# Attention steps on two batches of 64 tokens in quarter arrays, and the product of r and its decay on GpSimd

**Trace summary.** How to read it: one execution, slowest core, us unless ns; L and a number is a source line. 1 busy time by engine, 2 the same in 40 slices (tenths; PEclk the granted TensorE clock), 3 DMA queues, 4 the chain that set the end, 5 groups by cost and what they waited for, 6 DMA issues and landing times.

```text
span 844.7 us, 17496 instructions
## 1 busy us (share of the span) xinstructions
PE 791.2 (94%) x6242; PEld 754.6 (89%) x6242; DVE 590.7 (70%) x1125; ACT 354.2 (42%) x783; POOL 290.9 (34%) x305
## 2 busy tenths in 40 slices
PE   5999999239999999999999999999999999999996
PEld 4999987128899999999999999999999999999996
DVE  7999998787688658756866676677667766873211
ACT  4888886014434333423352334234423432343332
POOL 4344442002455313611351245035403531362133
PEclk9999999559999999999999999999999999999998
DMA  8566661024223101300230032012201210131000
GB/s 303 204 239 229 232 236 62 19 79 154 71 76 103 53 0 50 121 35 0 74 102 28 0 107 88 9 50 72 83 0 50 88 67 0 50 102 54 1 1 29
DMA packets 22407, 70.15 MB, mean 83 GB/s; under 512 B 2912, under 2 KB 9312, under 8 KB 22368
## 3 DMA queue, kind: packets, MB, share of 16 engines
q1 hardware_dynamic: 19296, 60.18, 20.5%
q0 software_dynamic: 3072, 9.44, 3.4%
HBM read 60.17 MB, written 9.44 MB: 82 GB/s over the span
## 4 chain that ended last, share of the span: by engine, by line
PE 73%; DVE 6%; issue 1%; POOL 1%; DMA 0%; ACT 0%; POOLq 0%; DVEq 0%; ACTq 0%
PE ps L1082 24%; PE ps L1086 23%; PE ps L1083 23%; PE ps L1043 1%; DVE at_q L844 1%; PE ps L1074 1%; DVE at_q L933 1%; PE ps L1065 0%; DMA rows<-x_rows,gather_ids 0%; DVE got L902 0%; POOL out L744 0%; POOL act_lo L730 0%; POOL w_out_lo L708 0%; DVE slot_add L905 0%; DVE cuts L841 0%
## 5 line engine op out<-in xcount | busy, mean ns | idle before, releaser
L730 POOL TENSOR_TENSOR act_lo<-gate,act_hi 128x384 fp32r<-128x384 f32 x128 | 152.7, 1193 | 348.4 <-ACT act_hi L799 348.1
L794 ACT ACTIVATE gate<-ps,three 128x384 f32<-128x384 f32 x128 | 74.5, 582 | 229.3 <-PE ps L1086 184.6
L1000 DVE SCALAR_TENSOR_TENSOR gate<-gate,ps 128x384 f32<-128x384 f32 x128 | 70.5, 552 | 95.8 <-ACT gate L794 93.1
L1082 PE MATMUL ps<-yT_hi,w_in_hi 128*128 128x384 f32 x384 | 133.4, 347 | 0.8 <-DVE gate L1000 0.8
L1082 PE MATMUL ps<-w_out_hi,act_hi 128*128 128x384 f32 x384 | 129.8, 338 | 0.0
L1083 PE MATMUL ps<-yT_hi,w_in_lo 128*128 128x384 f32 x384 | 129.4, 337 | 0.0
L1083 PE MATMUL ps<-w_out_lo,act_hi 128*128 128x384 f32 x384 | 128.5, 335 | 0.0
L1086 PE MATMUL ps<-yT_lo,w_in_hi 128*128 128x384 f32 x384 | 88.5, 338 | 0.0
L1086 PE MATMUL ps<-w_out_hi,act_lo 128*128 128x384 f32 x384 | 88.2, 337 | 0.1
L780 ACT ACTIVATE act_hi<-ps 128x384 fp32r<-128x384 f32 x64 | 31.5, 492 | 134.1 <-PE ps L1086 133.1
L984 DVE SCALAR_TENSOR_TENSOR act_lo<-ps,act_hi 128x384 fp32r<-128x384 f32 x64 | 35.5, 555 | 72.6 <-ACT act_hi L780 72.6
(11 more groups left out here) (182 smaller groups left out, 1547.6 us busy)
## 6 DMA issues: line engine op xcount, KB each, us to landing
raw<-in_w SPq DMA_DIRECT2D x48, 512.0 KB, 3.3
attn_wrk<-in_wrk SPq DMA_DIRECT2D x24, 770.5 KB, 4.5
attn_v<-in_v SPq DMA_DIRECT2D x24, 192.0 KB, 4.5
x_rows<-attn_x SPq DMA_DIRECT2D x24, 192.0 KB, 1.9
raw<-in_w_in SPq DMA_DIRECT2D x6, 512.0 KB, 5.3
raw<-in_w_out SPq DMA_DIRECT2D x6, 512.0 KB, 3.7
rows<-x_rows,gather_ids POOLq DMA_INDIRECT x24, 3.1
out<-rows,scatter_ids POOLq DMA_INDIRECT x24, 2.6
```

Of the source, the lines that this page charges most:

```text
L730: pool.tensor_tensor(act[1][:, (H1 + g) % 3, :], gate[:, g % 2, :], act[0][:, (H1 + g) % 3, :].bitcast(F32), ALU.subtract).then_inc(g_lo, 1)
L794: act_.activation(gate[:, g % 2, :], mid[g % 2], ACT.Relu, bias=three[:, 0:1]).then_inc(gate_relu, 1)
L1000: dve.scalar_tensor_tensor(gate[:, g % 2, :], gate[:, g % 2, :], 6.0, mid[g % 2], ALU.min, ALU.mult).then_inc(gate_ready, 1)
L1082: pe.matmul(out_, weights_hi, data_hi, start=start, stop=False)
```

**Timings so far.**

- time, median of 3 runs: 846.2 us
- the profiled execution's own time: 846.4 us
- its span in the trace: 844.7 us
- TensorE busy, share of the span: 791.2 us, 94%
- VectorE busy: 590.7 us, 70%
- ScalarE busy: 354.2 us, 42%
- GpSimd busy: 290.9 us, 34%
- in the stretch 80 to 96 us (attention): TensorE, VectorE, ScalarE, GpSimd busy: 16.00, 15.12, 13.33, 7.76 of 16 us
- granted TensorE clock in that stretch: 1.00

**Reference program.**

```python
# B, H, S, D = 4 batches, 8 heads, 768 tokens, 48 channels; float32
state = zeros(B, H, D, D)
for t in range(S):
    kt, vt, rt, wt = k[:, :, t], v[:, :, t], r[:, :, t], w[:, :, t]
    cur = einsum('bhd,bhe->bhde', u[None] * kt, vt)
    y[:, :, t] = einsum('bhd,bhde->bhe', rt, state + cur)
    state = wt[:, :, :, None] * state + einsum('bhd,bhe->bhde', kt, vt)
x = y.transpose(0, 2, 1, 3).reshape(B * S, H * D)
# then: 8 experts of 384 tokens each by a greedy choice over x @ w_gate, relu(x @ w1) @ w2 for each expert,
# and for all tokens h = x @ w_in, out = (h * clip(h + 3, 0, 6) / 6) @ w_out
```

**Change tried.** A step now takes two batches with 64 tokens of each (`HALVES`), in place of one batch with 128 tokens. The rows of the second half lie with the two heads of a pair swapped (`rows_of`), so that the four products of two heads and two halves use the four 64x64 quarters of TensorE's array. The number of steps stays 24; a pair of batches comes back every second step. rt moves from VectorE to GpSimd, and the orders of all engines are written anew: VectorE copies the masked scores and adds the total between `fade` and `grow`, and TensorE takes the scores, the past and `dS` one after the other. The scores and `dS` now lie in the same two banks of PSUM, and the masked copy waits for the `dS` beside it. The host lays out the inputs to match, the stores of x are split in two, and the tables of token numbers of the expert stage follow the new order of the tokens; the w_out tiles are only declared elsewhere.

```diff
-WF = PAIRS * (PT + 1)
+SUB = 64
+GROUPS = B // 2
+HALVES = PT // SUB
+WB = HALVES * PAIRS
+WF = WB * (SUB + 1)
+LINKED = STEPS - GROUPS
+H1, H2 = F1 // 128, F2 // 128
...
+def rows_of(head, half):
+
+    at = HP * (head if half == 0 else 1 - head)
+    return slice(at, at + HP)
+
+
+def tokens_of(half):
+    return slice(half * SUB, half * SUB + SUB)
...
-        state = sb("state", [128, B, PAIRS, HP])
-        total = sb("total", [128, 2, PAIRS, D])
+        state = sb("state", [128, GROUPS, HALVES, PAIRS, HP])
+        total = sb("total", [128, 2, HALVES, PAIRS, D])
         above = sb("above", [PT, PT])
-        earlier = sb("earlier", [PT, PT], I32)
-        u = sb("u", [128, PAIRS, HP])
+        earlier = sb("earlier", [PT, SUB], I32)
+        folded = sb("folded", [PT, SUB])
+        u = sb("u", [128, HALVES, PAIRS, HP])
...
-        ktT_ps, y_ps, dS_ps, x_ps = ps[:, 2], ps[:, 3], bank(4, D), bank(5, PICK)
+        ktT_ps, x_ps = ps[:, 2], bank(5, PICK)
+        BANK = PAIRS * 128
+        scores = ps[:, 0:2].rearrange("p h a t -> p h (a t)")[:, :, 0:PAIRS * SUB].rearrange("p h (a t) -> p h a t", a=PAIRS)
+        y_ps = [bank(i, SUB) for i in (3, 4)]
+        y_both = ps[:, 3:5].rearrange("p i a t -> p i (a t)")[:, :, 0:PAIRS * SUB]
+        dS_both = ps[:, 0:2].rearrange("p i a t -> p i (a t)")[:, :, PAIRS * SUB:PAIRS * (SUB + D)].rearrange(
+            "p i (a n) -> p i a n", a=PAIRS)
...
-                    pool.wait_ge(qk_ready, n + 1)
-                    if n + 1 < STEPS:
-                        times_rk(n + 1)
+                        times_rk(1)
+                    pool.wait_ge(fade_ready, n + 1)
+                    wait(pool, y_ready, n - B + 1)
+                    pool.tensor_tensor(rt[:, b].rearrange("p a (h t) -> p (a h) t", h=HALVES),
+                                       r[b].rearrange("p a (h t) -> p (a h) t", h=HALVES), faded[b][:, :, 0:SUB], ALU.mult
+                                       ).then_inc(rt_ready, 1)
+                if (old := stage(2)) and old[0] < LINKED:
+                    n, b, c = old
+                    ends_at = faded[b][:, :, SUB:SUB + 1].rearrange("p (a h) t -> p h a t", a=PAIRS)
+
+                    pool.wait_ge(total_ready, n + 1)
+                    pool.wait_ge(y_ready, n + 1)
+                    pool.tensor_tensor(state[:, n % GROUPS, :, :, 0:D], total[:, b % 2],
+                                       ends_at.to_broadcast([128, HALVES, PAIRS, D]), ALU.mult
+                                       ).then_inc(state_ready, 1)
+                if now:
+                    n, b, c = now
+                    if n + 2 < STEPS:
+                        times_rk(n + 2)
                     if b >= 2:
                         weights.lo_half(pool, weights.w_in, c, b - 2)
-                if (old := stage(2)) and old[2] < CHUNKS - 1:
-                    n, b, c = old
-
-                    pool.wait_ge(total_ready, n + 1)
-                    pool.tensor_tensor(state[:, b, :, 0:D], total[:, b % 2],
-                                       faded[b][:, :, PT:PT + 1].to_broadcast([128, PAIRS, D]), ALU.mult
-                                       ).then_inc(state_ready, 1)
...
-            dve.memset(begin_at[:, :, 0:1], 1.0).then_inc(begin_set, 1)
+            dve.memset(begin_at[:, :, 0], 1.0).then_inc(begin_set, 1)
+            dve.tensor_tensor(folded[:, :], ident[:, 0:SUB], ident[:, SUB:PT], ALU.add).then_inc(fold_ready, 1)
...
-                    wait(dve, state_ready, n + 1)
-                    dve.tensor_tensor_scan(fade[:, b, :], w[b][:, 0:WF], begin, 0.0, ALU.mult, ALU.add
-                                           ).then_inc(fade_ready, 1)
+                    wait(dve, state_ready, n + 1 - GROUPS)
+                    dve.tensor_tensor_scan(fade[:, b, :], w[b][:, 0:WF], begin, 0.0, ALU.mult, ALU.add).then_inc(fade_ready, 1)
                     dve.wait_ge(fade_ready, n + 1)
 
                     wait(dve, grow_ready, n)
-                    dve.reciprocal(finish_at[:, :, PT], faded[b][:, :, PT]).then_inc(over_ready, 1)
-                    wait(dve, y_ready, n - B + 1)
-                    dve.tensor_tensor(rt[:, b], r[b], faded[b][:, :, 0:PT], ALU.mult)
-                    dve.wait_ge(over_ready, n + 1)
-
-                    wait(dve, qk_ready, n)
-                    dve.tensor_tensor_scan(grow[:, ::-1], w[b][:, 1:WF + 1][:, ::-1], finish[:, ::-1], 0.0,
-                                           ALU.mult, ALU.add).then_inc(grow_ready, 1)
-                    dve.wait_ge(grow_ready, n + 1)
-                    dve.tensor_tensor(kt[:, b], k[b], grown[:, :, 1:PT + 1], ALU.mult).then_inc(qk_ready, 1)
+                    dve.reciprocal(finish_at[:, :, SUB], faded[b][:, :, SUB]).then_inc(over_ready, 1)
                 if prev := stage(1):
                     n, b, c = prev
                     if n == STEPS - 1:
                         choose_first()
                     dve.wait_ge(scores_ready, n + 1)
+                    wait(dve, dS_ready, min(n, LINKED))
                     dve.wait_ge(diag_ready, n + 1)
-                    dve.copy_predicated(aT[:, b % 2].rearrange("p h a t -> p (h a) t"),
-                                        earlier[:, :].unsqueeze(1).to_broadcast([PT, H, PT]),
-                                        ps[:, 0:2].rearrange("p h a t -> p (h a) t")).then_inc(masked, 1)
-                if (old := stage(2)) and old[2] < CHUNKS - 1:
+                    dve.copy_predicated(aT[:, b % 2], earlier[:, :].unsqueeze(1).unsqueeze(1).to_broadcast([PT, 2, PAIRS, SUB]),
+                                        scores).then_inc(masked, 1)
+                if (old := stage(2)) and old[0] < LINKED:
                     n, b, c = old
                     dve.wait_ge(dS_ready, n + 1)
-                    wait(dve, state_ready, n + 3)
-                    dve.tensor_tensor(total[:, b % 2], dS_ps, state[:, b, :, 0:D], ALU.add).then_inc(total_ready, 1)
+                    wait(dve, state_ready, n + 3 - GROUPS)
+                    dve.tensor_tensor(total[:, b % 2], dS_both, state[:, n % GROUPS, :, :, 0:D], ALU.add).then_inc(total_ready, 1)
+                if now:
+                    n, b, c = now
+                    dve.wait_ge(over_ready, n + 1)
+
+                    wait(dve, qk_ready, n)
+                    dve.tensor_tensor_scan(grow[:, ::-1], w[b][:, 1:WF + 1][:, ::-1], finish[:, ::-1], 0.0,
+                                           ALU.mult, ALU.add).then_inc(grow_ready, 1)
+                    dve.wait_ge(grow_ready, n + 1)
+                    dve.tensor_tensor(kt[:, b].rearrange("p a (h t) -> p (a h) t", h=HALVES),
+                                      k[b].rearrange("p a (h t) -> p (a h) t", h=HALVES), grown[:, :, 1:SUB + 1], ALU.mult
+                                      ).then_inc(qk_ready, 1)
             pipelined(2, step)
...
-                    last = act.activation(aT[:, b % 2, h, a, :], ident[:, :], ACT.Copy, scale=own[:, b % 2, a, h:h + 1])
+                    last = act.activation(aT[:, b % 2, h, a, :], folded[:, :], ACT.Copy, scale=own[:, b % 2, a, h:h + 1])
...
+            act.wait_ge(fold_ready, 1)
             copy_row(0)
 
             def copy_xT(n, b, c):
                 act.wait_ge(y_ready, n + 1)
-                act.activation(xT[:, b % 2], y_ps, ACT.Copy).then_inc(xT_ready, 1)
+                act.wait_ge(row_ready, min(n + 4, STEPS))
+                act.activation(xT[:, b % 2].rearrange("p a (h t) -> p h a t", h=HALVES),
+                               y_both.rearrange("p h (a t) -> p h a t", a=PAIRS), ACT.Copy).then_inc(xT_ready, 1)
...
+                    if n + 1 < STEPS:
+                        copy_row(n + 1)
                     act.wait_ge(own_copied, n + 1)
                     wait(act, y_ready, n - 1)
                     diagonal(b, 0)
-                    if c < CHUNKS - 1:
+                    diagonal(b, 1).then_inc(diag_ready, 1)
+                    if n < LINKED:
                         act.wait_ge(ktT_ready, n + 1)
                         wait(act, dS_ready, n - 1)
                         act.activation(ktT[:, b % 2], ktT_ps, ACT.Copy).then_inc(ktT_copied, 1)
-                    diagonal(b, 1).then_inc(diag_ready, 1)
                     if b == 1:
                         weights.hi(act, weights.w_in, bass.ds(c * PART, PART), c % 2, c // 2)
-                if now and n + 1 < STEPS:
-                    copy_row(n + 1)
...
-                wait(pe, total_ready, min(n - 2, STEPS - B))
-                for a in (0, 2, 1, 3):
-                    part = slice(HP * (a // 2), HP * (a // 2) + HP)
-                    last = pe.matmul(own_row_ps[part, :], u[:, a, :], rk[:, n % 2, a, :], start=(a % 2 == 0), stop=(a % 2 == 1),
-                                     skip_group_check=True)
+                for half in range(HALVES):
+                    for a in (0, 2, 1, 3):
+                        part = slice(HP * (a // 2), HP * (a // 2) + HP)
```

(158 more changed lines are left out.)

45 lines of the change are left out of this document (22 added, 23 removed).

**Effect.** Run time went up by 3.8%.

The changed kernel takes 878.7 us (median of 4 runs, 877.4 to 881.6) against 846.8 us: ratio 1.038, 95% interval 1.0351 to 1.0409. It is slower by 31.9 us; 857 us had been forecast.

The account below looks back on a forecast made before the run. Attention was taken as bound by VectorE and TensorE together. A loop of 3.16 (VectorE) + 2.7 (three groups) + 0.25 (latency) = 6.1 us, 0.45 over 5.66, adds 11 us over 24 steps: 857 us, 8 in 10 between 829 and 868.

Parts of the forecast that it names:

- the loop that was to slow it: Attention, VectorE's kt through TensorE's scores, past, dS and back through masked copy, total, grow: 6.1 us a step against 5.66.
- only neighbours overlap, 0.9 us a group: TensorE's scores, past and dS: only neighbouring products overlap, doubled count eats the halved columns, 0.9 us for each group.
- the strongest way to the other side: TensorE's four quarters run together: group 0.5 us, loop about 5.0, kernel about 831 us; chance of faster 0.37.
- That rt costs nothing on GpSimd: Attention: rt leaves VectorE, saving it about 0.69 us a step, and GpSimd has slack for it.

**Why the prediction was wrong.**

The direction was right, the reason and the size were not: 857 us were forecast, at most 868, and 878.7 measured. That the kernel came out slower, as forecast, was luck: the loop that was to slow it runs faster than the step of before.

**The main cause: TensorE ran out of instructions.** The change raises its matmuls from 85 to 157 a step, each with a weight load. In the changed kernel's trace TensorE stands still in the middle of groups or between them, for up to 2.7 us, with no engine that releases it. The pauses stand 124 to 126 matmuls apart or a multiple of that, and each ends 1.3 to 1.5 us after a 16 KB instruction packet has landed; between two of them 1.08 MB of loads went through with no such packet among them. Those outside the scores sum to 20.6 us, and to none in the kernel before. Two runs show both sides of it. With the inputs wrk (w, r and k) and v loaded only in the first four steps, the changed kernel took 856.8 us, 21.9 less, and these pauses fell to 7.8 us; the same edit left the kernel before at 847.8. With all loads, but one pass in place of two in scores, past, dS and y (93 matmuls a step), it took 846.2 us and these pauses were 0.9 us, with one of 1.09 us inside the scores. So at 157 matmuls a step the instructions come too late beside the bulk loads; at 85 or 93 they come in time beside the same loads. By an estimate from the packets' start times, the next 250 instructions are ready 5.2 us after TensorE begins a block of them, and a block lasts 4.3 us at 157 matmuls a step, 8.3 us at 85; without the loads they are ready after 3.6 us.

The Trainium skill, in "Runtime: NRT & Kernel Launch", section "Instruction fetch mechanics", says that instructions are refilled in blocks of 16 KiB, 256 instructions, and that crossing a boundary is mostly hidden. The trace agrees with the block (125 matmuls and as many loads are 250 instructions); that the crossing is hidden holds for the kernel before and not here, where it cost up to 2.7 us.

**The step that failed in the sum: "only neighbours overlap, 0.9 us a group".** The forecast put three groups of matmuls (scores, past, dS) at 2.7 us and 0.25 us of latency behind them into the loop. In undisturbed steps the groups take 0.49, 0.46 and 0.60 us, near the 0.5 of the strongest way to the other side that the prediction named. From the start of the scores to the masked copy it is 1.91 us, where 2.95 were put. Just behind a pause, at a granted clock of 0.50, the groups do take 0.9 us: the same number for another reason.

**The loop from kt through scores, past and dS to the masked copy, and through total and grow back to kt, is there, but does not cost what was said.** The forecast was 6.1 us a step; undisturbed steps take 5.34, against 5.66 before. The copy waits for ScalarE's diagonals (27.6 us in all) as well as for dS (22.2), a wait that the prediction did not have. By undisturbed steps alone the change would have won: 24 x 0.32 = 8 us, an estimate. That would be 839 us; the 831 us named for the other side lie below it.

**The term that was missing** was the instruction stream. The prediction counted the doubled instructions, and priced them only as time in the array. It asked neither how long a block of instructions lasts nor what its packet stands behind.

**That rt costs nothing on GpSimd fits the runs.** With rt back on VectorE the kernel took 876.2 us, within the spread of its runs of 878.7. What the prediction overlooked is that GpSimd's products now lie beside VectorE's kt: 960 ns for 692. Holding the product r times k back until kt was done gave 875.7 us, 3.0 less, which is also within the spread.

**Left open.** Without the later loads, and with r times k behind kt, the kernel still took 854.3 us, 8 more than before, with 8.5 us of pauses; that these are the 8 us is likely and not shown. How much of the 32.5 us that one pass saved comes from its shorter groups was not measured apart. The lower clock goes with the pauses (0.89 granted from 20 to 170 us, 1.00 before from 20 to 140) and was not tried by itself. An estimate: TensorE's attention groups are busy 148 us in the changed kernel and 138 without the later loads, at 0.89 and 0.96, so that up to 10 of those 21.9 us may be the clock, and 12.8 are pauses.

**What to carry to other kernels.**

When a change cuts products into smaller ones, count the instructions of the engine per step, and set the time that a block of 250 of them lasts against what the DMA queues carry in that time: here 157 matmuls a step paused beside 964 KB of loads a step (772.5 of wrk, 192 of v), and 85 did not. Pauses that no engine ends, in the middle of a group, at multiples of one count of instructions, are the sign of it. And a wait that a reordering drops (here r times k behind kt) may have kept two engines apart that slow each other; here that cost at most 3 us of 32.
